# Another split of seven operand remainders between GpSimd and the vector engine

## What was changed

GpSimd makes the remainders of operands 0, 2 and 4 in place of 1, 3 and 5; the vector engine makes those of 1, 3, 5 and 6 in place of 0, 2, 4 and 6. For every pair but the first, both steps of operand 5 (rounding and remainder) leave their place behind product 7 of the previous pair's last group and come after its product 4, just ahead of those of operand 6. The semaphore counts follow.

```diff
--- before.py
+++ after.py
@@ -93,6 +93,8 @@
 FIRST_SEVEN = (1, 2, 5, 6, 3, 7, 4)
 X_OP = {1: 0, 5: 1, 2: 2, 6: 3, 3: 4, 7: 5, 4: 6}
 X_SOURCE = (0, 2, 1, 3, None, 4, 5)
+POOL_X = (0, 2, 4)
+VECTOR_X = (1, 3, 5, 6)
 W_OP = {1: 0, 2: 1, 3: 2, 5: 3, 7: 4, 6: 5, 4: 6}
 
 TILE = {2: 0, 3: 1, 7: 3, 4: 2}
@@ -269,7 +271,8 @@
         where = {e: k for k, e in timed}
         if pair:
             final = max(n for n, g in enumerate(GROUPS) if g.pair == pair - 1)
-            timed.append((where["product", final, 4] + 0.9, ("split_x", pair, 6)))
+            timed += [(where["product", final, 4] + 0.5, ("split_x", pair, 5)),
+                      (where["product", final, 4] + 0.9, ("split_x", pair, 6))]
         else:
             timed += [(0.6 + k, ("split_x", 0, o)) for k, o in enumerate((1, 3, 4, 5, 6))]
         if pair < LAST_PAIR:
@@ -282,7 +285,7 @@
             else:
                 sums = [(final - 1 - early, i) for i in (1, 2, 3, 7)]
             timed += [(where["product", n, i] + 0.3, ("sum_x", pair + 1, k)) for k, (n, i) in enumerate(sums)]
-            for i in SEVEN[:-1]:
+            for i in SEVEN[:-2]:
                 timed.append((where["product", final, i] + 1.4, ("split_x", pair + 1, X_OP[i])))
         batches = [b for b in (3 + 2 * pair, 4 + 2 * pair) if b < BATCH] if pair < 3 else []
         if batches:
@@ -559,7 +562,9 @@
 
         def hi_count(pair, o):
 
-            return op_hi[o % 2], (4 - o % 2) * pair + o // 2 + 1
+            if o in POOL_X:
+                return op_hi[0], len(POOL_X) * pair + POOL_X.index(o) + 1
+            return op_hi[1], len(VECTOR_X) * pair + VECTOR_X.index(o) + 1
 
         def wout_made(s):
             return STEPS[s].pair == PAIRS1
@@ -706,7 +711,7 @@
                     subtract_q(e[1], e[2])
                 elif e[0] == "sum_q":
                     scale_q(e[1], e[2])
-                elif e[0] == "split_x" and e[2] % 2 == 1:
+                elif e[0] == "split_x" and e[2] in POOL_X:
                     split_x(e[1], e[2])
                 elif e[0] == "product":
                     _, n, i = e
@@ -1186,7 +1191,7 @@
                 if o in (1, 3, 5, 4):
                     act.wait_ge(x_summed, 4 * pair + (1, 3, 5, 4).index(o) + 1)
                 act.activation(xops[:, o, 0, :, 0:cols], x_source(pair, o), ACT.Copy)\
-                   .then_inc(op_hi[o % 2], 1)
+                   .then_inc(op_hi[0 if o in POOL_X else 1], 1)
 
             def at_once(e):
                 if e[0] == "gate":
@@ -1474,7 +1479,7 @@
                     first_value(e[1])
                 elif e[0] == "item" and ITEMS[e[1]][e[2]][0] != "QT":
                     item_out(e[1], e[2])
-                elif e[0] == "split_x" and e[2] % 2 == 0:
+                elif e[0] == "split_x" and e[2] in VECTOR_X:
                     split_x(e[1], e[2])
                 elif e[0] == "product":
                     _, n, i = e
@@ -1638,10 +1643,10 @@
 
                 o = X_OP[i]
                 if g.first:
-                    if o % 2:
-                        pe.wait_ge(op_lo_pool, 3 * g.pair + o // 2 + 1)
+                    if o in POOL_X:
+                        pe.wait_ge(op_lo_pool, len(POOL_X) * g.pair + POOL_X.index(o) + 1)
                     else:
-                        pe.wait_ge(op_lo_dve, 4 * g.pair + o // 2 + 1)
+                        pe.wait_ge(op_lo_dve, len(VECTOR_X) * g.pair + VECTOR_X.index(o) + 1)
                 of = wring[:, n % 2, W_OP[i], :, :]
                 for c in range(2):
                     hi, lo = of[:, 0, c * P:(c + 1) * P], of[:, 1, c * P:(c + 1) * P]
```

## The program it belongs to

```python
def _attn_ref(q, k, v):                       # 8 batches, 8 heads, 576 tokens, 64 wide
    q_s = np.exp(q - np.max(q, axis=-1, keepdims=True))
    q_s = q_s / (np.sum(q_s, axis=-1, keepdims=True) + 1e-09)
    k_s = np.exp(k - np.max(k, axis=2, keepdims=True))
    k_s = k_s / (np.sum(k_s, axis=2, keepdims=True) + 1e-09)
    kv = np.einsum('bhsd,bhse->bhde', k_s, v)
    return np.einsum('bhsd,bhde->bhse', q_s, kv)

def _moe_ref(x, w_gate, w_val, w_out):        # 4608 x 512, d_ff 1536
    g = x @ w_gate
    return (g / (1.0 + np.exp(-g)) * (x @ w_val)) @ w_out

def _moe2_ref(x, w1, w2, w3, w_out):          # d_ff 768
    return np.maximum(np.maximum(x @ w1, x @ w2), x @ w3) @ w_out
```

## Baseline

| | before |
|---|---|
| median of 3 runs | 1503.43 us (1500.14 to 1506.07) |
| profiled execution, its own time | 1500.6 us |
| its span in the profile | 1498.4 us |
| TensorE (PE) busy | 1464.3 us (98%) |
| vector engine (DVE) busy | 807.6 us (54%) |
| GpSimd (POOL) busy | 654.2 us (44%) |
| ScalarE (ACT) busy | 539.8 us (36%) |
| granted TensorE clock | 0.998 |

### Profiler output for the unedited kernel

The page is one execution under the profiler, slowest core; times in us unless marked ns, Lnnn a source line. Parts: engine busy times, 40 slices in busy tenths (PEclk is TensorE's granted clock), DMA queues, the critical chain, the costliest instruction groups (busy, mean ns, idle before and its releaser), DMA issues.

```text
span 1498.4 us, 20608 instructions
## 1 busy us (share of the span) xinstructions
PE 1464.3 (98%) x7002; PEld 1222.7 (82%) x7002; DVE 807.6 (54%) x1308; ACT 539.8 (36%) x964; POOL 654.2 (44%) x519
## 2 busy tenths in 40 slices
PE   7798999999999999999999999999999999999999
PEld 7677778888788888888888888888888888888898
DVE  5556576856867547664464444534533633533444
ACT  4545354534434324332242223444322322322222
POOL 5677655748524234331331242888722313312211
PEclk9999999999999999999999999999999999999999
DMA  8998586765867766746655563486775585475595
GB/s 271 335 348 284 179 301 218 275 239 199 305 210 238 237 204 194 226 131 194 220 180 177 180 207 126 158 327 245 261 254 174 159 280 178 134 246 177 169 329 190
DMA packets 150630, 335.68 MB, mean 224 GB/s; under 512 B 12800, under 2 KB 30208, under 8 KB 142848
## 3 DMA queue, kind: packets, MB, share of 16 engines
q1 hardware_dynamic: 144432, 323.08, 64.3%
q10 hardware_dynamic: 6096, 11.28, 2.3%
HBM read 259.08 MB, written 75.24 MB: 223 GB/s over the span
## 4 chain that ended last, share of the span: by engine, by line
PE 86%; DVE 5%; ACT 3%; issue 3%; DMA 2%; POOL 2%; ACTq 0%; DVEq 0%; POOLq 0%
PE round L1649 13%; PE round L1652 13%; PE round L1651 13%; PE y_bank L1677 8%; PE y_bank L1679 8%; PE y_bank L1678 8%; PE third_bank L1649 5%; PE third_bank L1652 5%; PE third_bank L1651 5%; PE att_bank L1582 2%; ACT xops L1188 1%; PE round L1539 1%; PE round L1540 1%; PE round L1541 1%; DMA q_sb<-q 1%
## 5 line engine op out<-in xcount | busy, mean ns | idle before, releaser
L656 POOL TENSOR_TENSOR h<-hid,h 128x512 fp32r<-128x512 f32 (+1 forms) x156 | 200.7, 1288 | 517.0 <-ACT h L1145 516.9
L1649 PE MATMUL round<-xops,wring 128*128 128x512 f32 (+1 forms) x930 | 356.5, 383 | 3.2 <-DVE c L1377 2.8
L1652 PE MATMUL round<-xops,wring 128*128 128x512 f32 (+1 forms) x930 | 352.9, 379 | 0.0
L1651 PE MATMUL round<-xops,wring 128*128 128x512 f32 (+1 forms) x930 | 352.6, 379 | 0.0
L1442 DVE TENSOR_TENSOR y_sb<-y_sb,y_bank 128x512 f32<-128x512 f32 x232 | 158.5, 684 | 227.6 <-PE y_bank L1679 227.1
L1649 PEld LDWEIGHTS round<-xops,wring 128*128 128x128 f32 x930 | 174.9, 188 | 37.5 <-DVE c L1377 3.2
L1652 PEld LDWEIGHTS round<-xops,wring 128*128 128x128 f32 x930 | 174.9, 188 | 33.4
L1651 PEld LDWEIGHTS round<-xops,wring 128*128 128x128 f32 x930 | 175.0, 188 | 31.7
L1145 ACT ACTIVATE h<-hid 128x512 fp32r<-128x512 f32 (+1 forms) x156 | 95.4, 612 | 203.2 <-DVE hid L1403 125.0
L1677 PE MATMUL y_bank<-h,wout 128*128 128x512 f32 x384 | 151.8, 395 | 0.0
L1679 PE MATMUL y_bank<-h,wout 128*128 128x512 f32 x384 | 149.8, 390 | 0.0
(11 more groups left out here) (198 smaller groups left out, 2549.3 us busy)
## 6 DMA issues: line engine op xcount, KB each, us to landing
wring<-kept SPq DMA_DIRECT2D x216, 512.0 KB, 4.0
wout<-kept_o SPq DMA_DIRECT2D x36, 1024.0 KB, 6.2
wring<-kept SPq DMA_DIRECT2D x108, 256.0 KB, 3.3
stage<-x_dram SPq DMA_DIRECT2D x32, 512.0 KB, 5.9
kept<-wring SPq DMA_DIRECT2D x9, 1792.0 KB, 9.5
kept<-wring SPq DMA_DIRECT2D x12, 1024.0 KB, 6.3
raw<-w_g SPq DMA_DIRECT2D x21, 512.0 KB, 5.6
x_dram<-y_sb SPq DMA_DIRECT2D x36, 256.0 KB, 4.2
```

The source lines that it names most:

```text
L656: pool.tensor_tensor(h[:, t, 1, 0:cols], hid[:, t, 0:cols], h[:, t, 0, 0:cols].bitcast(F32), ALU.subtract).then_inc(h_lo_ready, 1)
L1649: pe.matmul(dst[:, 0:g.cols], hi, x1, start=(i in (1, 5) and c == 0), stop=False, skip_group_check=True)
L1651: pe.matmul(dst[:, 0:g.cols], hi, x2, start=False, stop=False, skip_group_check=True)
L1652: mm = pe.matmul(dst[:, 0:g.cols], lo, x1, start=False, stop=(c == 1), skip_group_check=True)
```

## A guess before measuring

The tensor engine was taken to bound the kernel, busy 1464.3 us of the 1498.4 us span. From 1503.4 us, 1 us gained at the first hand-over and 0 at later ones gave 1502.4 us, range 1498.5 to 1507.

## Measured

Change in run time: +0.17%.

The changed kernel took 1506.01 us (median of 22 runs, 1502.71 to 1507.61) against 1502.88 us before (22 runs, 1499.88 to 1506.07). The ratio is 1.0017, 95% interval [1.0011, 1.0023]: a small loss, outside its uncertainty, where a gain of 1 us was forecast. Its profiled execution took 1504.05 us, with a span of 1501.9 us. It is one of the five of the 22 with a mean granted TensorE clock of 0.997, which took 1502.71 to 1504.05 us; the 13 with 0.994 or less took 1504.78 to 1507.61 us. So the median holds some 2 us that this profile does not show.

A forecast was written before the change was run, and what follows sets the result against it.

The forecast's parts named there:

- the change acts only on the nine hand-overs from one token pair to the next: Whole kernel: the change was said to act on the nine pair hand-overs, with no term for the opening.
- The work per pair stays three remainders on GpSimd and four on the vector engine: Every pair: the count of remainders per engine stays; only who meets whom at the hand-overs moves.
- The sum: Whole kernel: 1503.4 us less 1 us at the first hand-over, 0 at later ones, giving 1502.4 us.
- About 3.0 us is all it can give back there: Near the first hand-over: two tensor engine waits, 0.2 and 2.8 us, limit whatever the change removes to about 3.0 us.
- The gain at the first hand-over: First hand-over: a stretched vector remainder gives back 1.0 us and the 0.2 us GpSimd wait goes; 1 us gained.
- the two that were said to touch this work: Near the first hand-over: tensor engine waits of 0.2 us for a GpSimd remainder and 2.8 us for the sum releasing product 4.
- The later hand-overs: Later hand-overs: operand 5's 1.4 us remainder fits into 1.92 us of vector engine idle time; counted as 0.
- The way to the other side that was named: Eight later hand-overs: back-to-back vector remainders delay each about 1.4 us, 11 us in all, ending at 1513 us; slower chance 0.09.
- The sign of the sum: Whole kernel: 1 us faster, with chances 0.05 faster by over 0.5%, 0.86 within 0.5%, 0.09 slower.

## Afterwards

### Why the prediction was wrong, and what it had right

The main cause: the changed kernel is 3.1 us slower (1506.01 against 1502.88 us) because GpSimd, and no longer the vector engine, makes the remainder of operand 0 of the first token pair, about 130 us into the kernel, in the attention opening, where GpSimd is almost never idle (18.2 us busy of the 20 us from 120 to 140 us, before the change). With that one remainder moved some 20 us later, into GpSimd's idle time, the changed kernel took 1500.32 us; with it back on the vector engine in exchange for another, 1500.93 us. With only the first pair's division changed, the old kernel took 1505.84 us.

How it reaches the tensor engine: the 2.40 us remainder joins a GpSimd chain without a gap, and the vector engine's small addition of an epsilon, started at 132.26 us, is held up until 136.99 us, 4.73 us where it took 0.36 us. The vector engine's copies of attention results come behind it, and the tensor engine waits 3.83 us for them in place of 1.04 us. With the addition left out of both kernels the change gains: 1495.65 against 1499.16 us. The Trainium skill, "SBUF — State Buffer", section "Who interferes with whom", states the rule: a `tensor_scalar` whose operands lie in SBUF can take the pair of ports that the vector engine shares with GpSimd, and whoever comes second is blocked rather than slowed. The trace agrees in that the addition ends 0.07 us after a GpSimd instruction (136.99 and 136.92 us), and differs in how long: it was passed over as four GpSimd instructions ended, at 133.05 to 136.52 us. What decides at which end it gets in is open. Beside GpSimd instructions that also had no gap, it got in at the first end in the kernel before (0.36 us in all) and with operand 0 back on the vector engine (0.37 us), and at the second with the remainder moved later (2.03 us). So it is shown that the remainder at this place brings the long hold-up, and not by which rule.

Point by point:

- The step that failed is that the change acts only on the nine hand-overs from one token pair to the next. "The work per pair stays three remainders on GpSimd and four on the vector engine" was true as a count, but says nothing of when they are made. The first pair's operands 0 and 2 aren't made at a hand-over at all, but in the opening, at 128.84 us and later, and the change swaps their engine too. The code showed it: `whole_order` puts these two events among the opening's, and the new division holds for every pair. The sum has no term for the stretch from 120 to 140 us. The term that was left out is about 4.2 us in the profiled executions: 2.8 us of wait and 1.4 us from the lower clock behind it. In the medians it is larger: moving the one remainder gave 1506.01 - 1500.32 = 5.7 us. No profile shows where the other 1.5 us lie; of the changed kernel's executions, those with a mean granted clock of 0.994 or less took 1504.78 us and more, those with 0.997 at most 1504.05 us. The 5.7 us lost, less the 2.5 us gained at the first hand-over (below), are the 3.1 us measured, to 0.1 us.
- "About 3.0 us is all it can give back there", from two waits of the tensor engine (0.2 us for a GpSimd remainder and 2.8 us for the sum `c`), bounded the gain, and was taken for a bound of the whole effect. What the change could take was not bounded by the waits of the kernel before: the wait for `stage` had at most 1.04 us there and became 3.83 us.
- The gain at the first hand-over was forecast at 1 us, from a vector remainder that GpSimd's work had stretched to 2.41 us. Its mechanism was right and its size too small: 2.1 us in the profiled executions. The remainder took 1.23 us after the change, but the subtraction for `h`, which had been stretched in the same way to 2.48 us, went to 0.69 us as well, and that one stood on the path too: the tensor engine waited 0.68 us for it at 176.42 us before the change, and no longer does. The stretched subtraction had been named, but its wait was not among the two that were said to touch this work. With operand 0's remainder moved out of the crowded stretch, the changed kernel beat the old one by 1502.86 - 1500.32 = 2.5 us.
- The later hand-overs were forecast at 0, because a 1.4 us remainder would fit into 1.92 us of the vector engine's idle time, and cost nothing: with the first pair put back, the other eight as changed, the kernel took 1502.61 us, ratio 0.9996 [0.9987, 1.0005]. The argument held where it was read, with one size off. Beside GpSimd's work the two remainders took 4.47 us together, more than 1.4 + 2.38 us, but the idle time and the old remainder had taken 1.92 + 2.38 = 4.3 us, and the work behind them started where it had stood (956.51 against 953.15 us, in a trace that is 3.5 us later there). The tensor engine was busy all of the 40 us around.
- The way to the other side that was named, eight hand-overs at 1.4 us each, is refuted by the same run. The time moved to that side by another way.
- The time came out inside the range of 1498.5 to 1507 us, and within 0.5% of the kernel before, but by some luck: a loss of 4 to 6 us that was not seen and a gain of 2 to 2.5 us in place of 1 us partly cancelled. The sign of the sum, a gain of 1 us, did not come out.

### What to carry to other kernels

When a table says which engine does a job, list every place in time at which the job runs before costing the change, the first iteration above all; here eight of nine iterations were neutral and the first, in a stretch where one engine was almost never idle, decided the time. Ahead of adding work to GpSimd, look at what the vector engine does in the same microseconds: a 0.17 us vector operation became 4.73 us beside an unbroken GpSimd chain, and 0.36 us beside a chain that lacked one instruction. Waits of the trace before tell what a change can give back, not what it can take.

### What the hardware showed that was not expected

- A vector `tensor_scalar` of 96x8 fp32 elements in SBUF took 0.17 us at the median (of 48 in either trace), and 4.73 and 5.98 us in two kernels beside GpSimd instructions that followed one another without a gap. It did not get in at the first of their ends. In the kernel before and in two other variants, also beside such instructions, it got in at the first or second end and took 0.36 to 2.03 us. `tensor_reduce` and the reciprocal stayed at 0.68 and 0.20 us beside the same chain.
- After the tensor engine's wait of 3.83 us the granted clock was 0.50 from 137.8 to 141.2 us, though work had come back at 138.20 us. In this stretch the changed kernel fell back by another 1.4 us. After the wait of 5.08 us, with only the first pair's division changed, it was 0.50 from 136 to 139 us and 0.54 on average from 139 to 143 us.
- A shorter wait was followed by the lower clock in one execution and not in another: at the first hand-over, after 2.06 us, the clock was 0.50 from 190 to 192 us in the kernel with operand 0 back on the vector engine, and after 2.07 us it stayed at 1.00 in the changed kernel. One profile of each kernel can't tell how often either happens.
- Leaving out the 48 additions of the epsilon made the kernel before 1502.86 - 1499.16 = 3.7 us faster, 0.25% of its time, though each takes 0.17 us at the median.
